# Moving part of an attention softmax from GpSimd and VectorE to ScalarE, by bias and accumulator

## The edit

For the first two of the four pairs (BY_ACT = 2), ScalarE now reads the scores with the maximum not yet subtracted, takes the negated maximum as the bias of its exponential, and writes the sum of the row from its accumulator into `sm`. These are two instructions of 120 elements. For the other two pairs all stays as it was, on 240 elements: GpSimd applies the maximum (now by an addition, as the maximum is stored negated), one exponential follows, and VectorE sums. The semaphore counts are the same; ScalarE now also waits for the maximum itself.

```diff
--- before.py
+++ after.py
@@ -218,6 +218,7 @@
             return ap.unsqueeze(axis).broadcast_to(shape)
 
         LAG = 5
+        BY_ACT = PAIRS // 2
 
         KEYS_AT = {0: (3,), 1: (4,), 2: (5,)}
         VALUES_AT = {-1: (0, 1), 0: (2, 3), 1: (4, 5), 2: (6,), 3: (7,), 4: (8,), 5: (9,), 6: (10,), 7: (11,)}
@@ -439,8 +440,8 @@
                 if live(g):
 
                     after(pool, mx_ok, g + 1)
-                    pool.tensor_tensor(sc[:, u, :, :], sc[:, u, :, :], bcast(mx[:, u, :], 2, [P, PAIRS, KEYS]),
-                                       ALU.subtract).then_inc(sub_ok, 1)
+                    pool.tensor_tensor(sc[:, u, BY_ACT:, :], sc[:, u, BY_ACT:, :],
+                                       bcast(mx[:, u, BY_ACT:], 2, [P, PAIRS - BY_ACT, KEYS]), ALU.add).then_inc(sub_ok, 1)
                 if live(g, -1):
 
                     after(pool, rs_ok, g)
@@ -595,9 +596,13 @@
                 for n in beside(KEYS_AT, g):
                     keys(n)
                 if live(g):
+                    after(act, mx_ok, g + 1)
+                    after(act, pn_ok, g - 1)
+                    for a in range(BY_ACT):
+                        act.activation(ex[:, u, a, :], sc[:, u, a, :], ACT.Exp, bias=mx[:, u, a:a + 1],
+                                       accum_out=sm[:, u, a:a + 1])
                     after(act, sub_ok, g + 1)
-                    after(act, pn_ok, g - 1)
-                    act.activation(ex[:, u, :, :], sc[:, u, :, :], ACT.Exp).then_inc(ex_ok, 1)
+                    act.activation(ex[:, u, BY_ACT:, :], sc[:, u, BY_ACT:, :], ACT.Exp).then_inc(ex_ok, 1)
                 for n in beside(VALUES_AT, g):
                     if n % ST == ST - 1:
 
@@ -804,10 +809,10 @@
                         mask[:, bass.ds(kind, 1), :].broadcast_to([P, PAIRS, KEYS]), ALU.mult, ALU.add).then_inc(s_sb, 1)
                 if live(g, -1):
                     after(dve, ex_ok, g)
-                    dve.tensor_reduce(sm[:, w, :], ex[:, w, :, :], AX, ALU.add).then_inc(sm_ok, 1)
+                    dve.tensor_reduce(sm[:, w, BY_ACT:], ex[:, w, BY_ACT:, :], AX, ALU.add).then_inc(sm_ok, 1)
                 if live(g):
                     after(dve, s_sb, g + 1)
-                    dve.tensor_reduce(mx[:, u, :], sc[:, u, :, :], AX, ALU.max).then_inc(mx_ok, 1)
+                    dve.tensor_reduce(mx[:, u, :], sc[:, u, :, :], AX, ALU.max, negate=True).then_inc(mx_ok, 1)
                 if live(g, -1):
                     after(dve, sm_ok, g)
                     dve.tensor_scalar(sm[:, w, :], sm[:, w, :], 1e-9, None, ALU.add).then_inc(sme_ok, 1)
```

## The computation

```python
k_sum = k.reshape(B, H, nb, block, D).max(axis=3)
v_sum = v.reshape(B, H, nb, block, D).mean(axis=3)
scores_l = scale * q @ k.T          # kept where |i - j| < 16, else -1e9
scores_s = scale * q @ k_sum.T + np.log(block)
scores_all = np.concatenate([scores_l_m, scores_s], axis=-1)
scores_all = scores_all - np.max(scores_all, axis=-1, keepdims=True)
a = np.exp(scores_all)
a = a / (np.sum(a, axis=-1, keepdims=True) + 1e-09)
out = a @ np.concatenate([v, v_sum], axis=2)
```

## Where the time went without the edit

| | |
|---|---|
| time, median of 3 runs | 610.36 us (608.61 to 610.52) |
| the profiled execution's own time | 610.64 us |
| its span | 608.9 us |
| mean granted TensorE clock | 0.976 |
| busy over the span | PE 566.8 us (93%), DVE 326.6 (54%), ACT 258.9 (43%), POOL 153.2 (25%) |
| busy from 60 to 75 us, of 15 us | PE 13.56, DVE 12.39, ACT 9.38, POOL 13.44 |
| busy from 120 to 135 us, of 15 us | PE 15.00, DVE 7.35, ACT 6.51, POOL 0.00 |

### One profiled run, no edit

One profiled execution on the slowest core, in us unless ns is written; L12 is line 12 of the kernel. 1 busy time (PEld: TensorE's weight loads), 2 busy tenths in 40 slices (PEclk: granted clock), 3 DMA queues, 4 the chain that ended last, 5 costly groups with the idle time before them and its releaser, 6 DMA issues.

```text
span 608.9 us, 10091 instructions
## 1 busy us (share of the span) xinstructions
PE 566.8 (93%) x3106; PEld 461.5 (76%) x3107; DVE 326.6 (54%) x516; ACT 258.9 (43%) x408; POOL 153.2 (25%) x206
## 2 busy tenths in 40 slices
PE   4989988999999999999999999679899999999893
PEld 3557776788888888888888888567788888888672
DVE  6777786544545435454535656772827322158721
ACT  3446555544444444434534346422636122246420
POOL 3488886000000000000000001501725312136611
PEclk9999998999999999999999999869999999999898
DMA  7965757500000100000100330105934501117100
GB/s 196 239 142 141 177 138 226 225 1 0 0 0 1 69 1 1 0 0 1 69 1 0 136 142 17 70 18 220 333 121 163 187 34 52 34 58 262 65 17 24
DMA packets 62702, 54.55 MB, mean 90 GB/s; under 512 B 33679, under 2 KB 49039, under 8 KB 62672
## 3 DMA queue, kind: packets, MB, share of 16 engines
q1 hardware_dynamic: 60112, 46.56, 25.4%
q0 software_dynamic: 2560, 7.61, 3.5%
HBM read 47.86 MB, written 7.08 MB: 90 GB/s over the span
## 4 chain that ended last, share of the span: by engine, by line
PE 79%; POOL 7%; issue 5%; DVE 3%; DMA 2%; ACT 2%; SPq 0%; POOLq 0%; DVEq 0%; ACTq 0%
PE ps L1091 69%; PE ps L1085 5%; POOL pn L448 3%; PE ps L1200 2%; POOL sc L442 2%; POOL kcat L432 1%; DMA kst<-in_k_dram 1%; DVE onehot L870 1%; DVE w1s L1036 1%; PE ps L1112 1%; DMA qst<-in_q_dram 1%; PE ps L1137 1%; ACT w1s L712 1%; DVE hT_lo L934 1%; POOL kcat L431 0%
## 5 line engine op out<-in xcount | busy, mean ns | idle before, releaser
L484 POOL COPY gix<-gather_ix 128x1 int32 (+1 forms) x17 | 11.2, 660 | 290.1 <-DVE gather_ix L916 260.1
L1091 PE MATMUL ps<-w1s,xs_hi 128*128 (+1 forms) x240 | 79.5, 414 | 3.4 <-DVE xs_lo L929 3.4
L1091 PE MATMUL ps<-xhi,wi_hi 128*128 128x512 f32 x192 | 76.5, 399 | 0.2 <-DVE wi_lo L784 0.2
L1091 PE MATMUL ps<-wo_hi,g_hi 128*128 128x512 f32 x192 | 75.7, 394 | 0.4 <-DVE g_lo L840 0.4
L1091 PE MATMUL ps<-xhi,wi_lo 128*128 128x512 f32 x192 | 75.1, 391 | 0.0
L1091 PE MATMUL ps<-xlo,wi_hi 128*128 128x512 f32 x192 | 75.0, 391 | 0.0
L1091 PE MATMUL ps<-wo_hi,g_lo 128*128 128x512 f32 x192 | 74.8, 390 | 0.0
L1091 PE MATMUL ps<-wo_lo,g_hi 128*128 128x512 f32 x192 | 74.7, 389 | 0.0
L838 DVE TENSOR_TENSOR gf<-ps,sig 128x512 f32<-128x512 f32 x48 | 33.2, 691 | 60.8 <-ACT sig L631 60.8
L631 ACT ACTIVATE sig<-ps 128x512 f32<-128x512 f32 x48 | 28.7, 599 | 75.1 <-PE ps L1091 75.1
L1091 PEld LDWEIGHTS ps<-w1s,xs_hi 128*128 128x128 f32 x240 | 46.3, 198 | 13.0 <-issue 3.9
(11 more groups left out here) (191 smaller groups left out, 1052.5 us busy)
## 6 DMA issues: line engine op xcount, KB each, us to landing
over_xhi<-in_moe_w_dram SPq DMA_DIRECT2D x10, 1024.0 KB, 4.9
over_xlo<-in_moe_w_dram SPq DMA_DIRECT2D x20, 512.0 KB, 4.6
vwin<-in_v_dram SPq DMA_DIRECT2D x20, 192.0 KB, 3.0
kst<-in_k_dram SPq DMA_DIRECT2D x6, 512.0 KB, 4.9
qst<-in_q_dram SPq DMA_DIRECT2D x48, 64.0 KB, 3.0
vst<-in_v_dram SPq DMA_DIRECT2D x6, 512.0 KB, 5.1
x_rows<-x SPq DMA_DIRECT2D x12, 256.0 KB, 2.4
wi<-in_moe_w_in_dram SPq DMA_DIRECT2D x1, 2560.0 KB, 11.1
```

The source lines that it names most:

```text
L1091: last = pe.matmul(dst, lhs[x], rhs[y], start=start and i == 0, stop=stop and i == 2)
```

## Measured

Change in run time: -1.1%.

The changed kernel takes 603.94 us (median of 4 runs, 601.88 to 604.89) against 610.44 us (4 runs, 608.61 to 611.11) of the kernel before, timed beside it. The ratio is 0.9894, with a 95% interval of 0.9858 to 0.9929: 6.5 us faster, where 5.3 us were forecast, and inside the range. The profiled execution took 604.89 us, its span is 603.2 us (before: 610.64 and 608.9 us).

What follows compares the result with a forecast made beforehand. GpSimd was taken to bound attention's steady part, with TensorE next. Long groups 3.9 us plus short groups 2.4 us make 6.3 us; less 1 us for handovers and loads, 5.3 us: 605.0 us, range 602.3 to 609.0.

Steps and rivals of the forecast that it cites:

- The direction: Whole kernel: faster by over 0.3% with chance 0.78, within 0.3% 0.14, slower 0.08.
- GpSimd's busy time as what sets the pace: Attention's steady part: GpSimd carries the 2.95 us beat, busy 13.4 of 15 us, and only works in 3.44 us beats.
- The feed-forward stage: After attention: this stage, like the expert stage, is TensorE-bound and only starts earlier.
- The size of the shorter subtraction: GpSimd in attention: 240 elements a row instead of 480 take away half of 987 ns, 0.49 us, on the path.
- VectorE's row sum: Attention: the row sum loses about 0.3 of 0.65 us, on the loop through scores, sum, maximum and subtraction.
- The long groups: Eight attention groups with GpSimd's block-sum copy, beat 3.44 us: the whole 0.49 us comes back in each, 3.9 us.
- the first groups: Start of attention, up to 37 us: these groups wait for loads and TensorE and give nothing.
- The short groups: About twelve attention groups: TensorE takes over after roughly 0.2 us each, 2.95 to 2.75 us, giving 2.4 us.
- 1 us for handovers and loads: Deduction from the summed gain of 6.3 us, for gaps at the handovers and for loads, leaving 5.3 us.
- the short beat of 2.95 us: Attention's steady part: GpSimd carries it, score matmuls wait for its last copy; TensorE is runner-up with 0.19 us idle.
- ScalarE was expected to pay: Attention exponentials: some 0.3 us more plus unpriced accumulator cost, off the path, as ScalarE idles 0.85 us before each.
- The way to the other side: Half a microsecond per accumulator makes ScalarE's beat 3.5 us in all twenty groups, about 617 us; slower had chance 0.08.

## Afterwards

### Why the prediction was right, and where its terms were off

The main cause of the faster time is GpSimd's subtraction on 240 elements in place of 480, 587 ns in place of 987. With that alone, two of the four pairs left without their subtraction and ScalarE and VectorE doing all that they did before, the kernel took 602.73 us (ratio 0.9886, 0.9838 to 0.9934), as much faster as with the whole change (603.94 us, 0.9894, 0.9858 to 0.9929). With the accumulators alone, GpSimd applying the maximum to all 480 elements, it took 610.99 us (ratio 1.0028): no gain. From the score matmuls of group 9 to those of group 23 these two kernels took 39.49 and 44.23 us, the changed one 39.12, the one before 43.44. The accumulators save VectorE 0.25 us a group, and the kernel with bias but without them is not measurably slower than the whole change (605.24 us, ratio 0.9926, 0.9898 to 0.9955). In what follows a beat is the time from one group's score matmuls to the next group's, a long group is one in which GpSimd also copies block sums, and a short group is one without that copy.

- The direction was right, and so was GpSimd's busy time as what sets the pace, for the long groups: their beat fell from 3.44 to 3.04 us, by all that the subtraction lost. For the short groups it was not (below). The feed-forward stage behind it only started earlier, by 6.4 us, and was as long as before.
- The size of the shorter subtraction was put at half of 987 ns, 0.49 us. It is 0.40 us: 240 elements fewer save 400 ns of 987. If its time is a straight line in the length, which two lengths cannot show, 187 ns of it do not shrink (an estimate from these two). VectorE's row sum was given 0.3 us and lost 0.25 (651 to 399 ns).
- The long groups were counted as eight with 0.49 us each, 3.9 us. This term failed. Only four of the beats were 3.44 us and fell to 3.04 us or less, 13.76 to 12.13 us in all, 1.6 us. The other four such groups lie at the start, where loads and TensorE set the pace: up to group 9 only 0.5 us were won, and the beats of 3.69 us between groups 5 and 8 were the same before and after. The prediction itself said that the first groups give nothing, and counted them all the same.
- The short groups were given 0.2 us each, about twelve of them, with TensorE taking over at 2.75 us: 2.4 us. TensorE took over at less: its own work is 2.53 us a group (0.89 + 0.44 + 0.61 + 0.59 in the chain of waits, without a gap), and short beats were 2.5 to 2.7 us. There were ten of them between group 9 and group 23, not twelve, and they went down from 29.68 to 26.99 us, 2.7 us, although one of them became longer, 3.47 us. So the 2.4 us came out near by more time saved in fewer groups.
- In that longer beat TensorE waits 0.80 us for the load of a query block, which the SyncE queue issues among the weight loads and which took 4.55 us from issue to landing, where the median of these loads is 3.1. The same wait is there in the kernel with the shorter subtraction alone (1.04 us). The prediction had taken off 1 us for handovers and loads, and this is what it met.
- How the short beat of 2.95 us comes about was not read rightly, and this step of the prediction failed. The prediction let GpSimd carry it, with TensorE close behind, but GpSimd idled 0.36 us in it. Subtraction (0.99 us), exponential (0.60), row sum (0.65) and maximum (0.64) of consecutive groups follow on one another, and with the handovers they are 2.95 us. With the maximum put ahead of the row sum, and the addition of 1e-9 left out, the short beats were mostly 2.6 to 2.7 us with all of GpSimd's old work, and the kernel took 608.04 us; with the addition left out and the old order kept they were mostly 2.95 us and it took 610.05 us. A second loop has the row sum in it as well, over two groups: subtraction, product, copy of the keys, score matmuls, scaling on VectorE, row sum, maximum, subtraction. That new order takes the sum out of both loops, so it does not tell the two apart. That the chain through the exponential can set the beat is shown by the kernel with accumulators alone: there it is 3.07 us, and so is the beat. The subtraction lies in both, so the forecast direction did not depend on this reading.
- ScalarE was expected to pay some 0.3 us plus an unpriced sum for the accumulators, off the path. It pays 0.56 us: its exponential work runs from 63.80 to 64.96 us, 1.16 us, where it was 0.60 us long. Two exponentials more, with a bias on two of the three, are 0.37 us of that, and the two reads of the accumulators 0.19 us, since each overlaps what follows: without the accumulators the same work takes 0.97 us (63.68 to 64.65 us in that kernel's timeline). It stayed off the path by little: in its beat of 2.53 us, which is TensorE's, it is idle for 0.13 us. Sparing it the reads, at the price of VectorE's longer row sum, made nothing faster. The way to the other side that the prediction priced, half a microsecond an accumulator, was five times what they cost.
- Not in the sum at all: in the profiled executions 1.6 of the 6.4 us came behind the last score matmuls, where the kernel before ran at a granted clock of 0.74 and 0.83 for 8 us, that is partly at 1.2 GHz, and the changed one at 1.00. The length of this end goes with the clock in all eight kernels: 12.0 to 12.8 us in the five at full clock, 14.0 to 16.3 us in the three whose clock fell. Why it fell is open. From 92 to 100 us TensorE was busy for 6.2 us in the kernel before, where a fall followed, and for 6.0 us in the changed one, where none did; with the maximum put first in the old kernel it was busy for 5.5 us from 96 to 104 us, and the clock stayed at 1.00. Nor is it shown that the change keeps the clock up: each kernel was profiled once, and executions of the kernel before alone had mean clocks from 0.968 to 0.985 and times from 607.15 to 614.76 us. In the expert stage 0.7 us of the lead was lost again; the stretches at the lower clock lie elsewhere in it, and why was not tried.

So it was in part luck that the sum came out near the measured gain. In the profiled executions the parts are 0.5 us up to group 9, 1.6 in the long groups, 2.7 in the short ones and 1.6 at the end of the attention, less 0.7 in the experts: 5.7 us. The forecast of 3.9 + 2.4 - 1.0 = 5.3 us had the long groups too large, and had neither the start nor the end of the attention nor the loss in the experts.

### What to carry to other kernels

When an engine is said to carry a beat, look for its idle time inside the beat: the 0.36 us here meant that a loop of dependent steps set the pace. Then the order of two instructions on a neighbour can be worth nearly as much as less work (0.3 us a group here, with GpSimd's work unchanged and a 0.16 us addition on VectorE left out, which alone gained nothing). Count a saving only in those groups whose beat it can reach, and take the next limit from the engine's own instructions laid end to end (2.53 us), not from how little idle time it shows in a slower beat. Moving half of an operation from GpSimd to ScalarE paid here because ScalarE had room (about 1.0 us idle in a short group before the change, 0.13 us after it); the row sums that came with it cost ScalarE 0.19 us a group to spare VectorE 0.25 us, and the time did not show it.

### What the runs showed of the hardware

- Each exponential with an accumulator output is followed by a separate read of the accumulator, 189 ns for one value a partition. For rows of 120 elements that is half of the exponential's own 389 ns.
- The exponential of 120 elements takes 389 ns with the bias as a tile of one value a partition, and 295 ns without it: 94 ns for the operand. The Trainium skill (ScalarE: Activation LUTs, What ACT_TABLE_LOAD costs) gives about 93 ns for each such operand, and the trace agrees.
- VectorE's addition of a constant to four values a partition takes 0.16 us, but 0.86 us when it is started 0.15 us into GpSimd's subtraction: it ends with it. In the kernel before, a row sum started at 63.37 us, inside GpSimd's product of 62.66 to 63.65 us, and a reciprocal at 64.91 us, inside its subtraction of 64.67 to 65.66 us; both took their usual 0.65 and 0.17 us. The Trainium skill (SBUF — State Buffer, Who interferes with whom) says that VectorE's tensor_scalar can take the port pair that it shares with GpSimd, and that the engine which comes second waits for the whole instruction of the first; this trace agrees for the addition. Such a small instruction belongs ahead of GpSimd's work, or on the other side of it.
